# Gate and skip scores as dot products on VectorE instead of transposes and matmuls on TensorE

### What does this kernel compute?

```python
x = attention(q, k, v)                      # (2304, 512)
h = x @ w_in                                # (2304, 2048)
g = where(h >= 1, h, where(h <= -1, 0, (h + 1) ** 2 / 4))
x = g @ w_out                               # (2304, 512)
skip_score = x @ w_skip                     # one number per token
logits = x @ w_gate                         # 8 numbers per token
e_idx = argmax(logits)                      # expert; gate weight from softmax(logits)
# tokens with skip_score > 0 get x + gate * expert(x); the others stay x
```

### What was edited?

For the chunks 0 to 4 the transposes of the rows and the gate matmuls go. VectorE instead forms, for each of the 9 score columns and each of the 3 row tiles, one multiply-and-sum over 512 columns of `x_rows` against a row of weights that is the same in all partitions. The three for one score column come after the maximum of steps 1 to 9; route, gate and slots move to steps 10, 12 and 14, the rank matmuls to step 13, the list writes to step 15. The weight rows come by three broadcast transfers, two of them into places of `xt_all` that become free, for which `q_sb` and `xt_all` are stored chunk by chunk and the pieces of the loads of q and k are cut anew. The last chunk keeps transposes and matmuls.

```diff
-        xt_all, A_XT, _ = at("xt_all", [P, KD, N], F32)
+        xt_all, A_XT, _ = at("xt_all", [P, NCH, KD, CT], F32)
...
+        gates = [at(f"gates{i}", [P, 3, DM], F32, o)[0] for i, o in enumerate((A_XT32, A_XT, A_XT + 4 * KD * CT))]
+        xT32 = at("xT32", [P, TPC, DM], F32, A_XT + 8 * KD * CT)[0]
...
-        PIECES = ((0, 0, 2), (0, 2, 4), (1, 0, 4), (2, 0, 4), (4, 0, 4), (7, 0, 4), (12, 0, 4))
-        PIECE_END = (1, 1, 2, 4, 7, 12, NT)
+        PIECES = ((0, 0, 2), (0, 2, 4), (1, 0, 4), (2, 0, 4), (3, 0, 4), (6, 0, 4), (12, 0, 4))
+        PIECE_END = (1, 1, 2, 3, 6, 12, NT)
...
+            def load_gates(i):
+
+                sp.dma_start(gates[i][:, :, :].rearrange("p e d -> p (e d)"), gs_d[:, 3 * DM * i:3 * DM * i + 3 * DM].to_broadcast([P, 3 * DM])).then_inc(s["gate_in"], 16)
...
+            load_gates(0)
+            sp.wait_ge(s["xt_split_l"], 2)
+            load_gates(1)
+            sp.wait_ge(s["xt_split_l"], 4)
+            load_gates(2)
...
-                    if f == 8:
+                    if f == 15:
                         write_lists(c - 1)
...
+            def dots(r, e):
+
+                if e == 0:
+                    dve.wait_ge(s["x_copied"], TPC * (r + 1))
+                    dve.wait_ge(s["gate_in"], 48)
+                else:
+                    dve.wait_ge(s["dots_done"], E * r + e)
+                for j in range(TPC):
+                    stand_alone(dve, s["dve_passed"])
+                    last = nc.vector.tensor_tensor_reduce(
+                        out=TURNED[j][:, :], in0=x_rows[:, j, 0:DM], in1=gates[e // 3][:, e % 3, :],
+                        scale=1.0, scalar=0.0, op0=ALU.mult, op1=ALU.add, accum_out=lg[:, (E + 1) * j + e:(E + 1) * j + e + 1])
+                last.then_inc(s["logits_copied" if e == E else "dots_done"], 1)
+
+            def rowsT_out(j):
+                dve.wait_ge(s["xr_done"], j + 1)
...
-                        if f == 0:
-                            rowsT_out(r, 0)
-                            rowsT_out(r, 1)
-                        if f == 1:
-                            rowsT_out(r, 2)
-                        if f == 4:
-                            logits_out(r)
+                        if f - 1 in range(E + 1):
+                            dots(r, f - 1)
+                        if f == 10:
                             route(r)
-                        if f == 6:
+                        if f == 12:
                             gate(r)
-                        if f == 8:
+                        if f == 14:
                             place(r)
                             slots(r)
...
-            def logits(r, j):
-
-                pe.wait_ge(s["xr_copied"], TPC * r + j + 1)
+            def logits(j):
+
+                pe.wait_ge(s["xr_copied"], j + 1)
...
                 for f in range(begun, NF):
                     first_product(c, f)
                     if r is not None:
-                        if f == 0:
-                            for j in range(TPC):
-                                rows_transposed(r, j)
-                        if f - 2 in range(TPC):
-                            logits(r, f - 2)
-                        if f == 8:
+                        if f == 13:
                             ranks(r)
...
+        "gs_rows": np.concatenate([moe2_w_gate.T, moe2_w_skip[None, :]]).reshape(1, -1),
```

More of the change, by code:

```diff
@@ L96, in stand_alone, with build @@
     eng.sem_inc(sem, 1)
-def build(nc, q_d, k_d, v_d, w_in, w_out, w_gs, w1, w2, cst_d, base_d, over_d, tok_d, out):
+def build(nc, q_d, k_d, v_d, w_in, w_out, w_gs, gs_d, w1, w2, cst_d, base_d, over_d, tok_d, out):
     xr_d = nc.dram_tensor("x_rows", (N, XW), F32, kind="Internal").ap()
@@ L139, in build @@
         x_rows, _, _ = at("x_rows_sb", [P, TPC, XW], F32)
-        xT32, _, A_G_END = at("xT32", [P, TPC, DM], F32)
+        _, A_XT32, A_G_END = at("gate_place", [P, 3, DM], F32)
         cst, _, _ = at("cst", [P, 2 * P + 2 * TPC * E], F32)
@@ L160, in build @@
         assert top[0] <= nc.sbuf_usable_end, top[0]
-        q_sb = at("q_sb", [P, KD, N], F32, A_XT)[0]
+        q_sb = at("q_sb", [P, NCH, KD, CT], F32, A_XT)[0]
         A_KEEP = A_W + 8 * CHUNK
@@ L175, in build @@
         PIECE = 2048
+        place = top[0]
+        gates = [at(f"gates{i}", [P, 3, DM], F32, o)[0] for i, o in enumerate((A_XT32, A_XT, A_XT + 4 * KD * CT))]
+        xT32 = at("xT32", [P, TPC, DM], F32, A_XT + 8 * KD * CT)[0]
+        top[0] = place
         e_raw = [at(f"e_raw{i}", [P, PIECE], F32, A_XT + 4 * PIECE * i)[0] for i in range(4)]
@@ L226, in build @@
             l1_done rows_whole clipped squared g_done g_hi g_lo l2_done
-            x_copied xr_done xr_copied logits_done logits_copied probs_done route_step gate_step gated onehot_done
+            x_copied xr_done xr_copied logits_done logits_copied gate_in dots_done probs_done route_step gate_step gated onehot_done
             ranks_done ranks_read slots_done x_stored list_written
@@ L232, in build, with chunk_of @@
         block = ctx.enter_context(nc.Block())
+        def chunk_of(c, half):
+            return xt_all[:, bass.ds(c, 1), 2 * half:2 * half + 2, :].rearrange("p a k n -> p (a k) n")
         def weights(i, which):
@@ L268, in _, with load_q, load_k @@
         def _(sp):
-            def load_piece(i, x, x_d, what):
+            def load_q(i):
                 t, lo, hi = PIECES[i]
-                sp.dma_start(x[:, lo:hi, P * t:P * PIECE_END[i]], x_d[:, lo:hi, P * t:P * PIECE_END[i]]).then_inc(s[f"{what}{i}"], 16)
+                if PIECE_END[i] - t < TPC:
+                    piece = (slice(None), t // TPC, slice(lo, hi), slice(P * (t % TPC), P * (t % TPC) + P))
+                else:
+                    piece = (slice(None), slice(t // TPC, PIECE_END[i] // TPC))
+                sp.dma_start(q_sb[piece], q_d[piece]).then_inc(s[f"q_in{i}"], 16)
+            def load_k(i):
+                t, lo, hi = PIECES[i]
+                sp.dma_start(k_sb[:, lo:hi, P * t:P * PIECE_END[i]], k_d[:, lo:hi, P * t:P * PIECE_END[i]]).then_inc(s[f"k_in{i}"], 16)
             def load_values(t):
@@ L295, in _ @@
             sp.dma_start(bias[:, :, 0, :], base_d).then_inc(s["base_in"], 16)
[L296 to L299, removed]
+            load_q(0)
+            load_k(0)
+            load_q(1)
+            load_k(1)
             sp.dma_start(cst[:, :], cst_d).then_inc(s["cst_in"], 16)
-            load_piece(2, q_sb, q_d, "q_in")
-            load_piece(2, k_sb, k_d, "k_in")
+            load_q(2)
+            load_k(2)
             load_values(0)
-            load_piece(3, q_sb, q_d, "q_in")
-            load_piece(3, k_sb, k_d, "k_in")
+            load_q(3)
+            load_k(3)
             load_values(1)
             load_values(2)
-            load_piece(4, q_sb, q_d, "q_in")
-            load_piece(4, k_sb, k_d, "k_in")
+            load_q(4)
+            load_k(4)
             load_values(3)
@@ L314, in _ @@
             sp.sem_inc(s["x_stored"], 32)
-            load_piece(5, q_sb, q_d, "q_in")
-            load_piece(5, k_sb, k_d, "k_in")
+            load_q(5)
+            load_k(5)
             load_weights(0, "in")
@@ L320, in _ @@
             load_weights(0, "out")
-            load_piece(6, q_sb, q_d, "q_in")
-            load_piece(6, k_sb, k_d, "k_in")
+            load_q(6)
+            load_k(6)
             load_values(6)
@@ L517, in split_upper @@
                 after(act, s["l1_done"], NF * c)
-                nc.scalar.activation(xt_h[:, 2 * half:2 * half + 2, :], xt_all[:, 2 * half:2 * half + 2, bass.ds(CT * c, CT)],
+                nc.scalar.activation(xt_h[:, 2 * half:2 * half + 2, :], chunk_of(c, half),
                                      ACT.Copy).then_inc(s["xt_split_h"], 1)
@@ L549, in dense @@
                     nc.scalar.activation(g_h[:, f % 4, :], g_tmp[:, f % 2, :], ACT.Copy).then_inc(s["g_hi"], 1)
-                    if f == 5 and r is not None:
+                    if f == 11 and r is not None:
                         gate_exp(r)
@@ L675, in mixed_out @@
                 dve.wait_ge(s["pv_done"], g + 1)
-                nc.vector.tensor_copy(xt_all[:, PAIRS * half:PAIRS * half + PAIRS, P * t:P * t + P],
+                nc.vector.tensor_copy(xt_all[:, t // TPC, PAIRS * half:PAIRS * half + PAIRS, P * (t % TPC):P * (t % TPC) + P],
                                       MIXED[g % 2][:, 0:PAIRS * P].rearrange("p (a n) -> p a n", a=PAIRS)).then_inc(s["xt_copied"], 1)
@@ L695, in split_lower, with logits_out @@
                 cut = slice(2 * half, 2 * half + 2)
-                nc.vector.tensor_tensor(xt_l[:, cut, :], xt_all[:, cut, bass.ds(CT * c, CT)], xt_h[:, cut, :].bitcast(F32),
+                nc.vector.tensor_tensor(xt_l[:, cut, :], chunk_of(c, half), xt_h[:, cut, :].bitcast(F32),
                                         ALU.subtract).then_inc(s["xt_split_l"], 1)
-            def rowsT_out(r, j):
-                dve.wait_ge(s["xr_done"], TPC * r + j + 1)
+            def dots(r, e):
```

(24 more changed lines are left out.)

### What does the profiler show before the change?

The page is one execution under the profiler, slowest core; times in us unless marked ns, Lnnn a source line. Parts: engine busy times, 40 slices in busy tenths (PEclk is TensorE's granted clock), DMA queues, the critical chain, the costliest instruction groups (busy, mean ns, idle before and its releaser), DMA issues.

```text
span 567.9 us, 9728 instructions
## 1 busy us (share of the span) xinstructions
PE 539.1 (95%) x3390; PEld 475.1 (84%) x3390; DVE 262.9 (46%) x776; ACT 227.2 (40%) x585; POOL 185.8 (33%) x273
## 2 busy tenths in 40 slices
PE   4999998787999999999999999999999999999994
PEld 3677776576989899898998989989899898998984
DVE  3888787756772333423334233342333423334223
ACT  4888887755652332223322233222332223322221
POOL 5565464451432222242222322223222232222320
PEclk9999999989999999999999999999999999999997
DMA  8698211104300010200102001020010200102001
GB/s 247 218 382 317 46 55 39 37 3 175 121 1 1 1 57 2 57 0 1 55 0 56 0 0 55 0 56 0 0 55 0 56 0 0 55 2 57 1 1 58
DMA packets 19222, 32.18 MB, mean 57 GB/s; under 512 B 2017, under 2 KB 6498, under 8 KB 19186
## 3 DMA queue, kind: packets, MB, share of 16 engines
q1 hardware_dynamic: 18674, 31.65, 17.0%
q0 software_dynamic: 512, 0.08, 0.1%
HBM read 22.98 MB, written 8.74 MB: 56 GB/s over the span
## 4 chain that ended last, share of the span: by engine, by line
PE 87%; ACT 6%; issue 3%; DVE 2%; POOL 1%; DMA 1%; SPq 0%; DVEq 0%; ACTq 0%
PE bank L937 12%; PE bank L1025 12%; PE bank L939 12%; PE bank L938 12%; PE bank L1026 12%; PE bank L1027 12%; PE bank L969 4%; ACT probs L493 4%; PE bank L986 4%; PE bank L956 3%; PE bank L1046 3%; PE bank L1039 1%; POOL probs L391 1%; DMA k_sb<-in_k 1%; ACT probsT L502 1%
## 5 line engine op out<-in xcount | busy, mean ns | idle before, releaser
L401 POOL TENSOR_TENSOR g_l<-g_tmp,g_h 128x384 fp32r<-128x384 f32 x96 | 101.2, 1054 | 300.5 <-ACT g_h L549 284.5
L783 DVE TENSOR_SCALAR g_tmp<-bank 128x384 f32<-128x384 f32 x96 | 53.4, 557 | 191.4 <-PE bank L939 191.4
L542 ACT ACTIVATE g_tmp<-g_tmp 128x384 f32<-128x384 f32 x96 | 50.4, 525 | 224.7 <-DVE g_tmp L783 224.5
L937 PE MATMUL bank<-xt_h,win_h 128*128 128x384 f32 x384 | 130.0, 338 | 3.5 <-DVE g_tmp L788 3.5
L939 PE MATMUL bank<-xt_h,win_l 128*128 128x384 f32 x384 | 129.5, 337 | 0.0
L938 PE MATMUL bank<-xt_l,win_h 128*128 128x384 f32 x384 | 129.0, 336 | 0.0
L1025 PE MATMUL bank<-wout_h,g_h 128*128 128x512 f32 x288 | 114.0, 396 | 0.0
L1027 PE MATMUL bank<-wout_h,g_l 128*128 128x512 f32 x288 | 113.4, 394 | 0.0
L1026 PE MATMUL bank<-wout_l,g_h 128*128 128x512 f32 x288 | 113.2, 393 | 0.0
L391 POOL TENSOR_SCALAR probs<-probs,rden 128x256 f32<-128x256 f32 (+2 forms) x144 | 63.4, 465 | 53.6 <-DVE rden L662 53.6
L493 ACT ACTIVATE probs<-probs,nmax 128x256 f32<-128x256 f32 (+2 forms) x144 | 68.9, 481 | 30.0 <-DVE nmax L651 29.0
(11 more groups left out here) (66 smaller groups left out, 425.8 us busy)
## 6 DMA issues: line engine op xcount, KB each, us to landing
v_sb<-in_v SPq DMA_DIRECT2D x18, 256.0 KB, 2.9
out<-x_rows_sb SPq DMA_DIRECT2D x6, 768.0 KB, 3.5
win_raw<-in_w_in SPq DMA_DIRECT2D x4, 1024.0 KB, 10.7
wout_raw<-in_w_out SPq DMA_DIRECT2D x4, 1024.0 KB, 7.3
x_rows<-x_rows_sb SPq DMA_DIRECT2D x5, 769.5 KB, 5.8
q_sb<-in_q SPq DMA_DIRECT2D x1, 1536.0 KB, 10.5
k_sb<-in_k SPq DMA_DIRECT2D x1, 1536.0 KB, 13.8
q_sb<-in_q SPq DMA_DIRECT2D x1, 1280.0 KB, 6.7
```

Of the source, the lines that this page charges most:

```text
L401: nc.gpsimd.tensor_tensor(g_l[:, f % 4, :], g_tmp[:, f % 2, :], g_h[:, f % 4, :].bitcast(F32), ALU.subtract).then_inc(s["g_lo"], 1)
L937: pe.matmul(dst, ah, bh, start=(i == 0), stop=False)
```

### How long did it take before?

| | us | share of the span |
|---|---|---|
| measured, median of 3 | 569.74 | |
| profiled execution, time | 569.57 | |
| profiled execution, span | 567.9 | |
| TensorE matmul busy | 539.1 | 95% |
| VectorE busy | 262.9 | 46% |
| ScalarE busy | 227.2 | 40% |
| GpSimd busy | 185.8 | 33% |
| mean granted clock of TensorE | 0.992 | |

### What happened to the run time?

The edit saved 3.1% of the run time.

The changed kernel took 551.58 us (median of four runs, 551.07 to 551.86) against 569.76 us before: a ratio of 0.9686, with a 95% interval of 0.9667 to 0.9704. That is 18.2 us less. The profiled execution took 551.55 us, its span is 549.9 us.

A forecast was written before the change was run, and what follows sets the result against it. TensorE's stream was taken to bound the dense layer: 3.66 to 4.0 us leave per chunk, 18 to 20 us over five chunks. 569.7 less 19.5, plus 0.3 for the start, gives 550.5 us; range 547.5 to 555.

The forecast's parts named there:

- TensorE's stream: Dense layer: TensorE's step of 4.19 us sets the time; what leaves its stream leaves the time, 18 to 20 us.
- the slower matmul behind each of the four: TensorE, per chunk: the matmul after the transposes and each gate group is about 0.08 us longer; 4.0 us may go.
- The cost of the sums: VectorE, nine steps per chunk: three multiply-and-sums cost 2.1 to 2.4 us; its step ends in about 4.0 us.
- VectorE's gap of 2.48 us: Each dense-layer step: VectorE waits 2.48 us for TensorE's first product; the three sums go into this wait.
- the way to a slower kernel: VectorE's sums: 1.2 us each by GpSimd contention or slower operation, step 5.3 us, ending at 580 us; slower 0.04.
- a lag of some microseconds is free: TensorE's products in the dense layer wait only for VectorE's maximum two steps back, so such lateness costs nothing.
- 4 us for this lag: In the slower case nine VectorE steps exceed TensorE's by 10 us a chunk; a lag takes up 4 of them.
- 0.3 us aside: Added for the start: late loading of the last gate rows and new q and k cut may cost a microsecond once.

### Why the time was forecast nearly right, and which step failed

**What bounds the kernel.** The forecast took TensorE's stream, the sequence of its matmuls without a gap, as the limit of the dense layer, so that what leaves it leaves the time. That held, and it is the main cause of the measured 18.2 us: transposes and gate matmuls held TensorE for 3.8 to 3.9 us in each of five chunks, 19.2 us in all; 1.2 us of this were lost again at the start and the end of the profiled execution. A chunk took 71.08 us before and 67.26 us after. With these operations taken out of the old kernel and no scores computed at all, a chunk took 67.26 us as well, and the kernel took 551.8 us, against 551.6 us with the change.

**The size.** The forecast took 1.23 us for the transposes and three times 0.81 us for the gate matmuls, and 0.08 us for the slower matmul behind each of the four, 4.0 us at most. With the gate matmuls alone left out a chunk took 68.50 us, so they cost 2.58 us and the transposes 1.24 us. The sum of 3.82 us lies between the forecast's 3.66 us without and 4.0 us with the slower followers.

**The cost of the sums: this step failed.** The forecast was that three sums take 2.1 to 2.4 us, fit into VectorE's gap of 2.48 us, and that VectorE ends its step in about 4.0 us and keeps up with TensorE's 4.19 us. They take 2.67 us (506.08 to 508.75), VectorE's step is 4.29 us, and it falls behind. Two of the three cost what the forecast said, 0.61 and 0.65 us from start to start. The third takes 1.41 us, and GpSimd's operation began 0.54 us ahead of it. GpSimd in turn needs 1.48 us where it needs 1.02 us in steps without sums. The times read so: GpSimd waits until the second sum has ended, runs, and the third sum waits for it. The forecast had named such contention with GpSimd as the way to a slower kernel, at 1.2 us for each sum; it struck one sum of three. When the sums were moved half a microsecond later, the second took 1.50 us and the third 0.73 us. The kernel before shows the same wait where nothing else can fill the time: an addition of three columns on VectorE, begun while GpSimd's operation ran, took 0.65 us and ended with it (505.58 and 505.56 us), and 0.17 us where GpSimd did nothing. So the wait could have been read before the change. The Trainium skill, page SBUF — State Buffer, section Who interferes with whom, tells of one pair of ports that VectorE and GpSimd share, "an exclusive lock", wanted by a VectorE instruction with two inputs in SBUF and by a GpSimd instruction that reads SBUF. By that rule each side waits for a whole instruction of the other, and the trace agrees: 0.4 to 0.5 us more on GpSimd's operation, which had 0.54 us of a sum ahead of it, and 0.77 us more on VectorE's (1.50 in place of 0.73 us).

**Why that cost nothing.** The forecast also said that a product waits only for the maximum two steps back, so that a lag of some microseconds is free. This is what saved it. With three sums VectorE is 3.06 us late at the tenth step (2.3 us of it from the head of the chunk, where TensorE makes three first products in a row, the rest from 0.10 us per step), and a chunk is as long as without any sum (67.26 against 67.28 us; the kernel without sums took 550.5 us). With a fourth sum in each step VectorE's step was 4.94 us, the lag grew to 4.3 us, and from there TensorE waited, 0.5 us in each of six steps of the last chunk: a chunk took 71.80 us and the kernel 573.8 us, slower than before the change. With the sums moved half a microsecond later the step was 4.79 us, and a chunk grew by 3.1 us, as the same 4.3 us give. The forecast had 4 us for this lag, near enough; the 2.3 us that the head of a chunk takes of it were not in its account, so that they fitted was luck. By the 3.06 and 4.3 us the changed kernel is 1.2 us of lag away from the point at which VectorE sets its pace.

**The start.** The forecast set 0.3 us aside for the loads of the gate rows and the new pieces of q and k. The profiled execution lost 1.05 us before the first sum, but no run shows these as the reason: with the same loads and pieces, and no sums or four, the finished rows came at 198.73 and 198.31 us, against 198.79 us before the change and 199.84 us in the changed kernel. After an idle stretch of 3.5 us TensorE's granted clock was 0.50, the lower of its two levels, for 4 us in the profiled execution of the changed kernel, where it was 1.00 in that of the kernel before. The old kernel without its score work, with its old layout and loads, showed 0.65 in the same stretch. The kernel before had a low stretch earlier (0.80 and 0.77 from 116 to 124 us) and began the dense layer 1.44 us later than the changed kernel, so the 1.05 us are the net of both. The forecast of 550.5 us was 1.1 us under the 551.58 us; an execution of the kernel before alone was seen between 567.87 and 572.13 us.

### What carries over to other kernels?

Work that leaves the engine whose stream sets the time is worth its distance in that stream (1.24 us for 12 transposes, 0.86 us for four short gate matmuls, which are eight instructions in the trace), whatever it costs elsewhere, as long as the lag there stays within what is free: here 124 us on VectorE for 19 us on TensorE. Before filling an engine's gap, look at what a third engine does in it, and at how far the engine may fall behind before anything waits: the gap of one step alone decides neither. The first could be read from the trace of the kernel before, in the three columns that took 0.65 us beside GpSimd. Slack is a fixed amount that is used up: here the head of a chunk took 2.3 of its 4.3 us at once, a surplus of 0.10 us per step then stayed free for all nine steps, and the surplus of 0.75 us of the fourth sum (4.94 against 4.19 us) had used up the rest after a few steps and then cost in full.

### What did the runs show of the hardware?

- A multiply-and-sum of 512 float32 columns with both inputs in SBUF and the product written to PSUM took 0.69 to 0.73 us, 0.61 to 0.65 us from start to start; the read of its sum, 0.14 us, lay under the next operation.
- When GpSimd asks while a sum runs and another sum stands behind it, GpSimd comes next: its operation began at 506.80, the second sum ended at about 507.34, and the third, issued then, took 1.50 us in place of 0.73 us. A steady train of sums did not shut GpSimd out.
- A short operation waits as well: an addition of three columns with both inputs in SBUF took 0.65 us beside GpSimd's operation and 0.17 us without it, while a maximum over 24 columns with one input ran in 0.18 us beside it.
- The same idle stretch of 3.5 us on TensorE was followed by a granted clock of 1.00 in one execution and of 0.50, 0.57, 0.63, 0.65, 0.68 and 0.71 in the window from 136 to 140 us of six others; values between 0.50 and 1.00 are means of a stretch at the lower and one at the upper level. At 0.50 the products of the first step start every 0.32 us in place of 0.17 us. The Trainium skill, page TensorE: Matmul & The Clock Gate, section What's actually happening, says that this clock follows how busy TensorE has been lately, on a rhythm of its own that does not begin with the kernel. By that rule two executions of one kernel can differ here. The runs agree, since kernels that share their code up to that point differ as the others do: 1.00 and 0.65 with the old layout, 0.50 and 0.71 with the new one; no kernel has two traces here.
